# Three channel products of a fused attention and mixing kernel: three chunks of 512 tokens for four of 384

**Profiler page.** One profiled execution on the slowest core, in us unless ns is written; L12 is line 12 of the kernel. 1 busy time (PEld: TensorE's weight loads), 2 busy tenths in 40 slices (PEclk: granted clock), 3 DMA queues, 4 the chain that ended last, 5 costly groups with the idle time before them and its releaser, 6 DMA issues.

```text
span 411.3 us, 7233 instructions
## 1 busy us (share of the span) xinstructions
PE 384.0 (93%) x2654; PEld 359.0 (87%) x2654; DVE 186.2 (45%) x469; ACT 137.1 (33%) x272; POOL 212.7 (52%) x182
## 2 busy tenths in 40 slices
PE   7497767899789999999999999999999999999996
PEld 4386656787669999999999999999888899999996
DVE  2375656779995431113112366420035664433222
ACT  2175655758799030031110211422217421111000
POOL 5866775229898775073613677744006297431100
PEclk9598998999999999999999999999999999999999
DMA  8867752412410240002100111244000001000222
GB/s 258 311 191 207 259 168 73 130 50 70 132 38 2 76 127 2 0 2 58 44 0 2 49 54 52 60 115 108 0 2 0 0 2 51 2 0 19 97 96 96
DMA packets 13882, 30.84 MB, mean 75 GB/s; under 512 B 1696, under 2 KB 5024, under 8 KB 13856
## 3 DMA queue, kind: packets, MB, share of 16 engines
q1 hardware_dynamic: 13856, 30.49, 24.5%
HBM read 27.34 MB, written 3.15 MB: 74 GB/s over the span
## 4 chain that ended last, share of the span: by engine, by line
PE 75%; POOL 11%; DVE 7%; issue 5%; DMA 1%; SPq 0%; ACT 0%; POOLq 0%; DVEq 0%
PE ps L876 72%; POOL vtree L429 4%; POOL vs L454 2%; POOL ks L439 2%; DMA vt<-v_t 1%; DVE turns L772 1%; DVE wrh L656 1%; DVE xth L719 1%; DVE xtl L721 1%; DVE zr L785 1%; POOL wtl L414 1%; PE ps L927 1%; POOL ks L442 1%; DVE ang L776 1%; PE ps L966 1%
## 5 line engine op out<-in xcount | busy, mean ns | idle before, releaser
L796 DVE TENSOR_TENSOR resid<-resid,ps 128x384 f32<-128x384 f32 x32 | 17.7, 552 | 60.4 <-PE ps L876 60.4
L529 POOL TENSOR_TENSOR vnl<-vraw,vnh x12 | 16.9, 1444 | 36.4 <-ACT vnh L643 36.4
L549 ACT ACTIVATE probs<-probs,negmax 128x128 f32<-128x128 f32 x96 | 29.9, 398 | 7.8 <-DVE negmax L687 7.8
L876 PE MATMUL ps<-wrh,zl 128*128 128x384 f32 (+1 forms) x96 | 32.1, 334 | 0.0
L876 PE MATMUL ps<-wsh,vnl 128*128 128x384 f32 (+1 forms) x96 | 32.1, 334 | 0.0
L876 PE MATMUL ps<-wrh,zh 128*128 128x384 f32 (+1 forms) x96 | 32.1, 334 | 0.0
L876 PE MATMUL ps<-wsh,vnh 128*128 128x384 f32 (+1 forms) x96 | 32.1, 334 | 0.0
L876 PE MATMUL ps<-wsl,vnh 128*128 128x384 f32 (+1 forms) x96 | 32.1, 334 | 0.0
L876 PE MATMUL ps<-wrl,zh 128*128 128x384 f32 (+1 forms) x96 | 32.1, 334 | 0.0
L876 PE MATMUL ps<-wih,zh 128*128 x96 | 32.1, 334 | 0.0
L876 PE MATMUL ps<-wil,zh 128*128 x96 | 32.1, 334 | 0.0
(11 more groups left out here) (122 smaller groups left out, 1057.3 us busy)
## 6 DMA issues: line engine op xcount, KB each, us to landing
vs<-v_win SPq DMA_DIRECT2D x8, 585.0 KB, 4.6
kt<-k_t SPq DMA_DIRECT2D x8, 400.0 KB, 5.1
qs<-q_t SPq DMA_DIRECT2D x8, 384.0 KB, 4.5
vt<-v_t SPq DMA_DIRECT2D x8, 384.0 KB, 4.3
out<-resid SPq DMA_DIRECT2D x16, 192.0 KB, 1.9
raw<-w_tokr SPq DMA_DIRECT2D x8, 288.0 KB, 2.8
raw<-w_toki SPq DMA_DIRECT2D x6, 384.0 KB, 3.1
raw<-w_sg SPq DMA_DIRECT2D x8, 288.0 KB, 2.9
```

Source lines behind the costliest of these rows:

```text
L529: pool.tensor_tensor(rows(vnl[b], j, DM), rows(vraw[b], j, DM), rows(vnh[b], j, DM).bitcast(F32), ALU.subtract).then_inc(vnl_done, 1)
L549: last = act.activation(p, p, ACT.Exp, bias=negmax[s][:, j:j + 1], scale=-1.0)
L796: dve.tensor_tensor(resid_tile(k, c), resid_tile(k, c), ps[:, 4 + k, 0:CH], ALU.add).then_inc(mix_used, 1)
L876: last = pe.matmul(dst, a, b, start=n == 0, stop=n == len(every) - 1)
```

**Timings so far.**

| | before |
|---|---|
| time, median of 3 runs | 413.03 us (412.86 to 414.25) |
| the profiled execution: its own time / its span | 413.11 us / 411.3 us |
| PE / PEld busy | 384.0 us (93%) / 359.0 us (87%) |
| DVE / ACT / POOL busy | 186.2 / 137.1 / 212.7 us |
| mean granted TensorE clock | 0.979 |
| chain that ended last: PE / POOL / DVE | 75% / 11% / 7% of the span |
| chain from 225.00 to 408.18 us | one piece, PE |
| loads `raw<-w_in`, 256 KB: issue to landing | 2.7 us, median |
| stores `out<-resid`, 192 KB: issue to landing | 1.9 us, median |

**Task.**

```python
def _moe_ref(x, w_theta, w_tok_r, w_tok_i, w_ch):        # x: attention, (2, 768, 512)
    theta = x @ w_theta
    zr, zi = x * np.cos(theta), x * np.sin(theta)
    y = np.einsum('ts,bsd->btd', w_tok_r, zr) + np.einsum('ts,bsd->btd', w_tok_i, zi)
    u = x + y
    return u + np.maximum(u @ w_ch, 0.0)

def _moe2_ref(x, w_in, g_ln, w_sg, b_sg, w_out):          # d_ff = 1024
    h = gelu_tanh(x @ w_in)
    u, v = h[..., :512], h[..., 512:]
    v_n = (v - mean(v)) / np.sqrt(var(v) + 1e-06) * g_ln
    v_s = np.einsum('ts,bsd->btd', w_sg, v_n) + b_sg[None, :, None]
    return x + (u * v_s) @ w_out
```

**Change tried.** The three products take 3 chunks of 512 tokens, with matmuls of 512 columns in place of 384. The high and low parts are stored by channel tile over all tokens, and ScalarE and GpSimd handle 512 tokens at a time for `uh`, `ul`, `x2h` and `x2l`; `gated`, `gh` and `gl` stay in 4 pieces. The 8 weight jobs of `w_in` stand in program order as 3, 3 and 2 per chunk on VectorE and GpSimd, where they stood as 2 per chunk. Loops over chunks are written out. The output is stored in 12 pieces of 128 x 512.

```diff
@@ -54,6 +54,10 @@
 KD = DM // P
 CH = 384
 NCH = T // CH
+WIDE = 512
+NWIDE = T // WIDE
+MIXED = (24, 28, 32)
+GATED = (2, 3, 4)
 WARM = 3
 BIG = 1e9
 SCALE = 1.0 / np.sqrt(D)
@@ -233,15 +237,20 @@
         def by_k(t):
             return t.rearrange("p (k t) -> p k t", k=KD)
-        def chunk(t, c):
-            return t[:, ds(c * (KD * CH), KD * CH)]
         def resid_tile(k, c):
             return resid[:, ds(c * CH + k * T, CH)]
-        def resid_chunk(c):
-            return by_k(resid[:, :])[:, :, ds(c * CH, CH)]
+        def wide_tile(t, k, c):
+            return t[:, ds(c * WIDE + k * T, WIDE)]
+        def wide_chunk(t, c):
+            return by_k(t[:, :])[:, :, ds(c * WIDE, WIDE)]
+        def half_chunk(t, c):
+            return by_k(t[:, :])[:, :, ds(c * CH, CH)]
         def scores(h, g):
@@ -397,12 +406,12 @@
             for n in range(JOBS_OUT):
                 load_w(w_out, n, J_OUT + n, n % 2, DM)
-            with sp.Fori(0, NCH) as c:
+            for c in range(NWIDE):
                 for k in range(KD):
                     sp.wait_ge(o_added, c * KD + (k + 1))
                     sp.dma_start(out[ds(c * KD + k, 1), :, :].rearrange("a p t -> (a p) t"),
-                                 resid_tile(k, c)).then_inc(stored, 16)
-            sp.wait_ge(stored, 16 * NCH * KD)
+                                 wide_tile(resid, k, c)).then_inc(stored, 16)
+            sp.wait_ge(stored, 16 * NWIDE * KD)
         @block.gpsimd
@@ -509,17 +518,16 @@
                                        ALU.subtract).then_inc(zil_done, 1)
             for n in range(JOBS_CH):
                 lo("ch", n, J_CH + n, n % 2)
-            with pool.Fori(0, NCH) as c:
+            for c in range(NWIDE):
                 pool.wait_ge(uh_done, c + 1)
-                pool.tensor_tensor(by_k(chunk(ul, c)), resid_chunk(c), by_k(chunk(uh, c).bitcast(F32)),
+                pool.tensor_tensor(wide_chunk(ul, c), wide_chunk(resid, c), wide_chunk(uh, c).bitcast(F32),
                                    ALU.subtract).then_inc(ul_done, 1)
-            for c in range(NCH):
-                for j in range(2):
-                    n = 2 * c + j
-                    lo("in_u" if n < KD else "in_v", n % KD, J_IN + n, j)
+            for c in range(NWIDE):
+                for n in range(3 * c, min(3 * c + 3, JOBS_IN)):
+                    lo("in_u" if n < KD else "in_v", n % KD, J_IN + n, n % 2)
                 pool.wait_ge(x2h_done, c + 1)
-                pool.tensor_tensor(by_k(chunk(x2l, c)), resid_chunk(c),
-                                   by_k(chunk(x2h, c).bitcast(F32)), ALU.subtract).then_inc(x2l_done, 1)
+                pool.tensor_tensor(wide_chunk(x2l, c), wide_chunk(resid, c), wide_chunk(x2h, c).bitcast(F32),
+                                   ALU.subtract).then_inc(x2l_done, 1)
             with pool.Fori(0, NCH) as c:
                 for j in range(2):
                     lo("sg", c * 2 + j, c * 2 + (J_SG + j), j)
@@ -533,7 +541,7 @@
                 lo("out", n, J_OUT + n, n % 2)
             for c in range(NCH):
                 pool.wait_ge(gh_done, c + 1)
-                pool.tensor_tensor(chunk(gl, c), gated[c % 2][:, :], chunk(gh, c).bitcast(F32),
+                pool.tensor_tensor(half_chunk(gl, c), by_k(gated[c % 2][:, :]), half_chunk(gh, c).bitcast(F32),
                                    ALU.subtract).then_inc(gl_done, 1)
@@ -614,18 +622,18 @@
                     act.wait_ge(zi_done, j + (b * TPB + 1))
                     act.activation(rows(zh, j + b * TPB, DM), rows(zi, j + b * TPB, DM), ACT.Copy
                                    ).then_inc(zih_done, 1)
-            with act.Fori(0, NCH) as c:
-                act.wait_ge(mix_used, c * KD + (16 + KD))
-                act.activation(by_k(chunk(uh, c)), resid_chunk(c), ACT.Copy).then_inc(uh_done, 1)
-            with act.Fori(0, NCH) as c:
+            for c in range(NWIDE):
+                act.wait_ge(mix_used, MIXED[c])
+                act.activation(wide_chunk(uh, c), wide_chunk(resid, c), ACT.Copy).then_inc(uh_done, 1)
+            for c in range(NWIDE):
                 act.wait_ge(chan_used, c * KD + KD)
-                act.activation(by_k(chunk(x2h, c)), resid_chunk(c), ACT.Copy).then_inc(x2h_done, 1)
+                act.activation(wide_chunk(x2h, c), wide_chunk(resid, c), ACT.Copy).then_inc(x2h_done, 1)
             act.preload_act_table(ACT.Gelu_apprx_tanh)
-            with act.Fori(0, NCH) as c:
+            for c in range(NWIDE):
                 for k in range(KD):
                     act.wait_ge(gate_done, c * KD + (k + 1))
-                    act.activation(gate[:, ds(c * (KD * CH) + k * CH, CH)], ps[:, 4 + k, 0:CH],
+                    act.activation(wide_tile(gate, k, c), ps[:, 4 + k, 0:WIDE],
                                    ACT.Gelu_apprx_tanh).then_inc(gate_used, 1)
             for b in range(B):
                 for j in range(TPB):
@@ -644,7 +652,7 @@
                                    ).then_inc(vnh_done, 1)
             for c in range(NCH):
                 act.wait_ge(gated_done, c + 1)
-                act.activation(chunk(gh, c), gated[c % 2][:, :], ACT.Copy).then_inc(gh_done, 1)
+                act.activation(half_chunk(gh, c), by_k(gated[c % 2][:, :]), ACT.Copy).then_inc(gh_done, 1)
         @block.vector
@@ -806,15 +814,13 @@
                     hi("ch", n, J_CH + n, n % 2, (J_CH + n) // 2)
             dve.wait_ge(mix_used, 32)
-            for c in range(NCH):
-                for j in range(2):
-                    n = 2 * c + j
-                    hi("in_u" if n < KD else "in_v", n % KD, J_IN + n, j, (J_IN + n) // 2)
+            for c in range(NWIDE):
+                for n in range(3 * c, min(3 * c + 3, JOBS_IN)):
+                    hi("in_u" if n < KD else "in_v", n % KD, J_IN + n, n % 2, (J_IN + n) // 2)
                 for k in range(KD):
                     dve.wait_ge(chan_done, c * KD + k + 1)
-                    dve.scalar_tensor_tensor(out=resid_tile(k, c), in0=ps[:, k, 0:CH], scalar=0.0,
-                                             in1=resid_tile(k, c), op0=ALU.max, op1=ALU.add
+                    dve.scalar_tensor_tensor(out=wide_tile(resid, k, c), in0=ps[:, k, 0:WIDE], scalar=0.0,
+                                             in1=wide_tile(resid, k, c), op0=ALU.max, op1=ALU.add
                                              ).then_inc(chan_used, 1)
             with dve.Fori(0, NCH) as c:
                 for j in range(2):
@@ -856,14 +862,14 @@
                     if c == 0:
                         hi("out", k, J_OUT + k, k % 2, (J_OUT + k) // 2)
                 dve.wait_ge(sg_used, (c + 1) * KD)
-                dve.tensor_tensor(gated[c % 2][:, :], gated[c % 2][:, :], chunk(gate, c), ALU.mult
+                dve.tensor_tensor(by_k(gated[c % 2][:, :]), by_k(gated[c % 2][:, :]), half_chunk(gate, c), ALU.mult
                                   ).then_inc(gated_done, 1)
-            dve.wait_ge(chan_used, NCH * KD)
-            with dve.Fori(0, NCH) as c:
+            dve.wait_ge(chan_used, NWIDE * KD)
+            for c in range(NWIDE):
                 for k in range(KD):
                     dve.wait_ge(o_done, c * KD + (k + 1))
-                    dve.tensor_tensor(resid_tile(k, c), resid_tile(k, c), ps[:, k, 0:CH], ALU.add
+                    dve.tensor_tensor(wide_tile(resid, k, c), wide_tile(resid, k, c), ps[:, k, 0:WIDE], ALU.add
                                       ).then_inc(o_added, 1)
@@ -1019,41 +1025,35 @@
                             mix(part, b, h)
-            def over_chunks(stage):
-                stage(0)
-                with pe.Fori(1, NCH) as c:
-                    stage(c)
-            def chunk_product(wh, wl, xh, xl, first_bank, ready, used, done):
-                def stage(c):
-                    pe.wait_ge(ready, c + 1)
+            def wide_product(wh, wl, xh, xl, first_bank, ready, ready_at, used, done):
+                for c in range(NWIDE):
+                    pe.wait_ge(ready, ready_at[c])
                     for k in range(KD):
-                        if not isinstance(c, int):
+                        if c:
                             pe.wait_ge(used, c * KD + (k - 3))
-                        products(ps[:, first_bank + k, 0:CH],
+                        products(ps[:, first_bank + k, 0:WIDE],
                                  [(wh[:, j * DM + k * P:j * DM + (k + 1) * P],
                                    wl[:, j * DM + k * P:j * DM + (k + 1) * P],
-                                   xh[:, ds(c * (KD * CH) + j * CH, CH)],
-                                   xl[:, ds(c * (KD * CH) + j * CH, CH)]) for j in range(KD)]
+                                   wide_tile(xh, j, c), wide_tile(xl, j, c)) for j in range(KD)]
                                  ).then_inc(done, 1)
-                return stage
             pe.wait_ge(w_lo, J_IN)
             pe.wait_ge(scaled_done, NT)
```

(20 more changed lines are left out.)

**Estimate beforehand.** TensorE was taken to bound the kernel from 225 us to the end. Sum: 413.0 - 2.0 (matmuls) + 5.8 (waits) + 0.5 (last add and store) = 417.3 us, range 414.5 to 419.5.

**Outcome.** The edit cost 0.83% of the run time.

The changed kernel is slower: 417.15 us (median of 6 runs, 416.95 to 417.9) against 413.91 us for the kernel before on the same chip (6 runs, 412.86 to 414.94). The ratio is 1.0083, with a 95% interval of 1.0064 to 1.0103. The profiled execution took 416.95 us, its span is 415.2 us.

What follows compares the result with a forecast made beforehand.

Steps and rivals of the forecast that it cites:

- fewer, longer matmuls: Channel, gate and value products: 144 wide matmuls instead of 192 narrow ones save 0.68 us per stage, 2.0 us in all.
- TensorE waits twice: Channel stage, before second and third chunks: third and sixth weight pieces load late behind remainders, so banks empty late; 5.8 us.
- The waits: Bank 0 free about 238.6, wanted 236.2: 2.4 us; second chunk's bank free near 253.0, wanted 249.6: 3.4 us.
- The tail: End of the kernel: the last add and the larger last store add 0.5 us.
- The strongest way to the other side: Third and sixth pieces arrive in time; only columns and tail count, ending at 411.5 us; chance of faster 0.06.

**Why the prediction was right.**

The main cause of the slowdown is the order of the eight weight pieces of `w_in`, 3, 3 and 2 per chunk, together with the two load buffers: VectorE rounds a third piece before it empties the PSUM banks, and that piece can be loaded only after GpSimd's long remainder. TensorE waited twice for it, 4.4 us in all, and lost 1.6 us more to half the clock behind the second wait. With the pieces back at two per chunk and everything else wide as in the change, the kernel took 411.14 us (0.9956 of the kernel before) instead of 417.15 us (1.0083 of it). With the order kept and a buffer of their own for the third and sixth piece, it took 411.29 us. With that order alone in the kernel before, its chunks left at 384 tokens, it took 420.66 us against 413.37 us.

- Forecast: 417.3 us, slower. Measured: 417.15 us, 1.0083 (1.0064 to 1.0103) of the kernel before. In the two profiled executions the span grew by 3.9 us: +5.6 in the channel stage (`u @ w_ch`), -0.7 in the gate stage (the gate half of `x @ w_in`), +0.1 in the value product and the token mixing, -0.6 in the output stage with the tail (from the last add on), and -0.5 because the stage before happened to end earlier (224.9 against 225.4 us), which the change doesn't touch. That the total is met to 0.15 us is in part luck: the forecast added 4.3 us to 413.0, and the change cost 3.2 us on the 413.91 us that the kernel before took beside it.
- Forecast: fewer, longer matmuls save 0.68 us in each of three stages. Measured: the gate stage went from 33.3 to 32.6 us; without the waits, with the pieces at two per chunk, the channel stage goes from 33.2 to 32.6. The Trainium skill, page "TensorE: Matmul & The Clock Gate", section "Back-to-back issue gap", gives N / 2.4 + 2.5 ns for N columns as the gap of an isolated matmul, and says itself that a stream of weight loads and matmuls is paced otherwise. By that a stage would save about 0.1 us (192 gaps of 162.5 ns against 144 of 215.8, an estimate from that page). The trace of this stream decides, and it differs: 33.3 us over 192 matmuls are 0.173 us each and 32.6 us over 144 are 0.226, about 13 ns above the columns at 2.4 GHz at either width.
- Forecast: TensorE waits twice, since VectorE rounds a third piece before it empties the banks, and that piece is loaded only after a remainder that stands behind GpSimd's long operation. This was right link by link: the remainder of the activations took 4.60 us, the remainder of the weights 1.26, the load 2.78, and VectorE stood 10.05 us before that piece.
- The waits were sized at 2.4 and 3.4 us, 5.8 in all. They came to 1.85 and 2.57 us: the pace of 0.227 us would have put the next matmuls at 235.95 and 248.77 us, and they started at 237.80 and 251.34. This term of the sum was too large by about 1.4 us, because the links were placed late. The remainder that the third piece's load waits for was put to end near 234.6 us and ended at 233.67; bank 0 was put free near 238.6 us and was written again at 237.80, while TensorE wanted it at 235.95 where 236.2 was forecast. The sixth piece was put to land near 251.7 us and landed at 250.14.
- What the sum had no term for is TensorE's clock. After the second wait the granted clock fell from 1.00 to 0.50, and from 252.33 to 255.97 us nine matmul intervals took 3.64 us where the pace makes 2.04: 1.6 us lost. It happened to fill the gap that the oversized waits left, so that the total was met more closely than its parts.
- The tail was sized at +0.5 us. From the last add's start to the end of the span it took 3.0 us before and 3.2 after: +0.2.
- The strongest way to the other side was that both pieces arrive in time, for 411.5 us. Two kernels that were altered to that end did just that: 411.14 us with two pieces per chunk, 411.29 us with the two additional buffers.

**What to carry to other kernels.**

When work is cut into fewer chunks, the side jobs that stand between the chunks are dealt out anew. Follow each of them back through its buffer: with two buffers, the third job of a group waits for a reuse that another engine grants only in its own order. Put such a job behind the operations that free the next stage's banks, or give it a buffer. And price a wait of TensorE with the slower matmuls that the trace may show behind it.

**What the runs showed of the hardware.**

Behind waits of TensorE of 1.49 us (kernel before, with the pieces as 3, 3 and 2), 1.70 us (changed kernel) and 1.72 us (changed kernel, with the pieces as 2, 3 and 3) the granted clock stayed at 1.00; behind those of 2.41 us (changed kernel) and 2.82 us (kernel before, with the pieces as 3, 3 and 2) it fell to 0.50, that is 1.2 GHz, for about 3 us. In both cases the first matmuls after the wait still ran at full pace. The length of the wait alone does not decide it. Earlier in the kernel before, TensorE waited 2.11 us until 34.69 us, and the clock was 0.50 from 35.5 to 38.5 us; it waited 2.11 us until 52.53 us and 2.12 us until 61.01 us, and the clock was 1.00 from 52.5 to 57.0 and from 61.0 to 66.0 us. That the waits cause the falls is suggested by these traces and not shown: no run varied the wait alone.

A cast on VectorE that takes 0.43 us took 4.69 us in the changed kernel with the two additional buffers, where it started at 239.75 us, 0.18 us after GpSimd's `x2l` of 4.59 us (239.57 to 244.16 us); it ended 0.28 us after that. A cast of 4.25 us in the same kernel and one of 3.17 us in the kernel before with the pieces as 3, 3 and 2 also ended 0.28 us after the `x2l` beside which they started. So these casts were held up until GpSimd was done, not slowed down. This agrees with the Trainium skill, page "SBUF — State Buffer", section "Who interferes with whom", by which a cast in one of VectorE's two-port modes and a GpSimd instruction share a pair of ports that the one issued first holds to its end. Whether these casts ran in such a mode no run shows. The adds, which read one operand from PSUM, were not held up: in the changed kernel with two pieces per chunk one ran at 242.22 us in 0.69 us beside such an operation.
